# Pairing the score levels of a gated linear attention: levels 4 and 8, and levels 16 and 32, as one TensorE step each

### Which function is being tuned?

```python
# q, k, v, f_logit: [4, 8, 768, 48]
f = sigmoid(f_logit)
for t in range(768):
    state = f[t, :, None] * state + outer(k[t], v[t])
    y[t] = q[t] @ state
x = heads joined: [4, 768, 384]
u = x + (x.T @ U @ V).T                      # rank 32
x2 = u + relu(u @ w_ch1) @ w_ch2             # 384 -> 1536 -> 384
h = relu(x2 @ w_in)                          # 384 -> 1024
out = (h * sigmoid(conv3(h))) @ w_out        # 1024 -> 384
```

### What does the change do?

For the nine later duos, levels st = 2 and 3 (halves of 4 and 8) are made in one TensorE step, in the slot of st = 3, and levels 4 and 5 (halves of 16 and 32) in one step, in the slot of st = 5. The second level of a step has its own q and k: q in `gates[0]` (whose values are used up by then), k in `near_p`. VectorE and GpSimd write the halves that they scale there, and ScalarE copies the other halves from `q_t` and `k_t`. In PSUM the second level lies 32 columns beside the first. The load of the next duo's gates moves from st = 1 to st = 5. The first three duos keep their order.

```diff
+PAIR_ENDS = (LEVELS - 3, LEVELS - 1)
 def on_pe(n, st):
-    return n < DUOS or st >= 2
+    return n < DUOS or st in PAIR_ENDS
...
+def besides(n, st):
+    return 2 * (n - DUOS) + st // 2
...
+        def q_at(n, st):
+            return gates[0] if near(n) and st in (LEVELS - 3, LEVELS - 2) else q_t[q_of(n)]
+        def k_at(n, st):
+            return near_p if near(n) and st in (LEVELS - 3, LEVELS - 2) else k_t[set_of(n)]
...
             def load_f(n):
                 if set_before(n) is None:
                     sp.wait_ge(cleared_k, 2 * n + 1)
+                elif n > DUOS:
+                    sp.wait_ge(level_done, levels(n - 1, LEVELS - 1))
...
-                        elif st == 1:
+                        elif st == LEVELS - 1:
                             load_f(n)
...
-                if st < LEVELS:
+                if near(n) and st < LEVELS:
+                    if st == PAIR_ENDS[0]:
+                        pe.wait_ge(x_copied, copies(set_before(n)))
+                    else:
+                        pe.wait_ge(level_taken, taken(n, PAIR_ENDS[0]))
+                    for level in (st - 1, st):
+                        c, half = 1 << level, 32 * (level - st + 1)
+                        pe.wait_ge(k_ready, gated(n, level - 1))
+                        pe.wait_ge(q_ready, scaled(n, level - 1))
+                        if level == st:
+                            pe.wait_ge(q_beside, besides(n, st))
+                            pe.wait_ge(k_beside, besides(n, st))
+                        for u in range(2):
+                            for r in range(PAIRS):
+                                for par, ch in QUADRANTS:
+                                    rows, o, first, g = slice(C * par, C * par + D), C * ch, at(u, r, ch), u * PAIRS + r
+                                    moving = split_blocks(q_at(n, level)[rows, first:first + C], c)[:, :, 1, :]
+                                    mm = pe.matmul(banks[o:o + C - c, par, g * C + half:g * C + half + 32],
+                                                   k_at(n, level)[rows, first:first + C - c],
+                                                   moving, start=True, stop=True, skip_group_check=True)
+                    mm.then_inc(level_done, 1)
+                elif st < LEVELS:
...
+            def copy_beside(n, st):
+                c = 1 << st
+                act.wait_ge(q_ready, scaled(n, st - 1))
+                act.wait_ge(k_ready, gated(n, st - 1))
+                nc.scalar.copy(split_blocks(q_at(n, st + 1)[0:PR, :], c)[:, :, 0, :],
+                               split_blocks(q_at(n, st)[0:PR, :], c)[:, :, 0, :]).then_inc(q_beside, 1)
+                if st == 2:
+                    act.wait_ge(near_summed, near_step(n, NEAR_STEPS - 1))
+                nc.scalar.copy(split_blocks(k_at(n, st + 1)[0:PR, :], c)[:, :, 1, :],
+                               split_blocks(k_at(n, st)[0:PR, :], c)[:, :, 1, :]).then_inc(k_beside, 1)
             def attention(n, st):
-                if st == LEVELS - 2 and not by_vector(n, st):
+                if near(n) and st in (2, LEVELS - 2):
+                    copy_beside(n, st)
+                elif st == LEVELS - 2 and not by_vector(n, st):
...
+            def paired_levels(n, st):
+                c = 1 << st
+                if st in PAIR_ENDS:
+                    dve.wait_ge(level_done, levels(n, st))
+                dve.wait_ge(q_ready, scaled(n, st - 1))
+                products_made(dve, n, st)
+                old, new = q_at(n, st)[0:PR, :], q_at(n, st if st in PAIR_ENDS else st + 1)[0:PR, :]
+                nc.vector.tensor_tensor(split_blocks(new, c)[:, :, 1, :], split_blocks(old, c)[:, :, 1, :],
+                                        block_product(products(gates[0], blocks[0], st), c, 0), ALU.mult).then_inc(q_ready, 1)
+                if st == PAIR_ENDS[0]:
+                    take_scores(n, st - 1).then_inc(level_taken, 1)
+                    merge_products(n, st)
+                    dve.wait_ge(level_taken, taken(n, st - 1))
+                    take_scores(n, st, C // 2).then_inc(level_taken, 1)
+                    return
+                merge_products(n, st)
+                if st == PAIR_ENDS[1]:
+                    dve.wait_ge(level_taken, taken(n, PAIR_ENDS[0]))
+                    take_scores(n, st - 1).then_inc(level_taken, 1)
...
-                k, ends = k_t[i][0:PR, :], products(gates[i], blocks[i], st)
+                old, ends = k_at(n, st)[0:PR, :], products(gates[i], blocks[i], st)
+                new = k_at(n, st + 1)[0:PR, :] if near(n) and st in (2, LEVELS - 2) else old
...
+                    elif st == 2:
+                        pool.wait_ge(near_summed, near_step(n, NEAR_STEPS - 1))
...
-                    nc.gpsimd.tensor_tensor(view, view, gated_by, ALU.mult).then_inc(k_ready, 1)
+                    made = view if new is old else split_blocks(new, c)[:, :, 0, :]
+                    nc.gpsimd.tensor_tensor(made, view, gated_by, ALU.mult).then_inc(k_ready, 1)
```

More of the change, by code:

```diff
@@ L206 @@
 SCALED_AT = numbered(lambda t: t[0] == "att" and t[2] < LEVELS)
-TAKEN_AT = numbered(lambda t: t[0] == "att" and t[2] >= 0 and by_vector(t[1], t[2]) and on_pe(t[1], t[2]))
+TAKEN_AT = numbered(lambda t: t[0] == "att" and (t[2] in (2, *PAIR_ENDS) if t[1] >= DUOS else t[2] >= 0 and by_vector(t[1], t[2])))
 QUARTER_AT = numbered(lambda t: t[0] == "att" and t[2] == LEVELS - 2 and not by_vector(t[1], t[2]))
@@ L458, in bass_gla_lowrank_mix_ffn_gated_conv_ffn @@
         near_half = sem("near_half")
+        q_beside, k_beside = sem("q_beside"), sem("k_beside")
         near_moved, near_added, near_taken = sem("near_moved"), sem("near_added"), sem("near_taken")
@@ L736, in attention @@
                     own_sums(range(2))
-                if st < LEVELS:
+                if near(n) and st < LEVELS:
[20 more added lines that the diff above has]
+                elif st < LEVELS:
                     c = 1 << st
-                    if near(n) and st == 2:
-                        pe.wait_ge(x_copied, copies(set_before(n)))
                     if (n, st) != (0, 0):
@@ L744, in attention @@
                         pe.wait_ge(q_ready, scaled(n, st - 1))
-                        if not on_pe(n, st - 1):
-                            pass
-                        elif by_vector(n, st - 1):
+                        if by_vector(n, st - 1):
                             pe.wait_ge(level_taken, taken(n, st - 1))
@@ L1036, in attention @@
                     act.wait_ge(level_done, levels(n, st))
-                    if by_vector(n, st - 1):
-                        act.wait_ge(level_taken, taken(n, st - 1))
+                    if near(n):
+                        act.wait_ge(level_taken, taken(n, st))
                     else:
                         act.wait_ge(quarters_taken, quarters(n))
+                    first = C // 2 if near(n) else 0
                     for half in range(2):
@@ L1044, in attention @@
                             scores[set_of(n)][rows, :].rearrange("p (g two c) -> p g two c", two=2, c=C // 2)[:, :, 1, :],
-                            banks.rearrange("p b (g x) -> p (b g) x", x=C)[rows, :, 0:C // 2]).then_inc(last_taken, 1)
+                            banks.rearrange("p b (g x) -> p (b g) x", x=C)[rows, :, first:first + C // 2]).then_inc(last_taken, 1)
                 elif st == T:
@@ L1211, in constants, with take_scores @@
                 nc.vector.tensor_tensor(first[:, :, 1], odd, pair, ALU.add).then_inc(masks_ready, 1)
-            def take_scores(n, st):
+            def take_scores(n, st, first=0):
                 banks, sc = duo_banks[set_of(n)], scores[set_of(n)]
@@ L1216, in take_scores @@
                 if st == 0:
-                    nc.vector.copy_predicated(
+                    return nc.vector.copy_predicated(
                         sc[:].rearrange("p (g m two) -> p g m two", g=BLOCKS, two=2),
                         first_mask[:].rearrange("p (o m two) -> p o m two", o=1, two=2).broadcast_to([P, BLOCKS, 32, 2]),
-                        from_psum.rearrange("p g (two m) -> p g m two", two=2)).then_inc(level_taken, 1)
-                    return
+                        from_psum.rearrange("p g (two m) -> p g m two", two=2))
                 c = 1 << st
-                nc.vector.copy_predicated(
+                return nc.vector.copy_predicated(
                     sc[:].rearrange("p (g n two c) -> p g n two c", g=BLOCKS, two=2, c=c)[:, :, :, 1, :],
@@ L1226, in take_scores @@
                         [P, BLOCKS, C // (2 * c), c]),
-                    from_psum[:, :, 0:32].rearrange("p g (n c) -> p g n c", c=c)).then_inc(level_taken, 1)
+                    from_psum[:, :, first:first + 32].rearrange("p g (n c) -> p g n c", c=c))
             def update_states(n, ccs):
@@ L1312, in take_near @@
                 dve.wait_ge(near_added, near_duos(n))
-                dve.wait_ge(level_taken, taken(n, LEVELS - 2))
```

(26 more changed lines are left out.)

### What did one profiled run look like?

The page is one execution under the profiler, slowest core; times in us unless marked ns, Lnnn a source line. Parts: engine busy times, 40 slices in busy tenths (PEclk is TensorE's granted clock), DMA queues, the critical chain, the costliest instruction groups (busy, mean ns, idle before and its releaser), DMA issues.

```text
span 685.7 us, 20255 instructions
## 1 busy us (share of the span) xinstructions
PE 657.0 (96%) x8860; PEld 623.4 (91%) x8860; DVE 452.8 (66%) x729; ACT 284.7 (42%) x580; POOL 314.7 (46%) x262
## 2 busy tenths in 40 slices
PE   3897999999999999999999999999999999999998
PEld 2785789899999899999999899999999899999997
DVE  6988687786877765767777876666786641212654
ACT  2145634442567522123367532213367541112674
POOL 6573874783742442652653353461763220030522
PEclk9999999999999999999999999999999999999999
DMA  8422542522101210202101120300101010000010
GB/s 189 124 78 58 150 141 83 148 58 72 28 2 58 59 52 25 71 6 59 39 2 59 48 63 2 93 6 25 28 2 36 2 37 0 1 1 1 0 36 35
DMA packets 28169, 33.93 MB, mean 49 GB/s; under 512 B 9040, under 2 KB 21072, under 8 KB 28080
## 3 DMA queue, kind: packets, MB, share of 16 engines
q1 hardware_dynamic: 26864, 30.66, 16.8%
q10 hardware_dynamic: 1216, 1.97, 1.2%
HBM read 27.31 MB, written 4.72 MB: 47 GB/s over the span
## 4 chain that ended last, share of the span: by engine, by line
PE 81%; DVE 8%; POOL 3%; issue 3%; ACT 2%; DMA 1%; SPq 0%; DVEq 0%; ACTq 0%; POOLq 0%
PE acc L913 8%; PE acc L918 7%; PE acc L914 7%; PE hb L894 7%; PE hb L895 7%; PE hb L896 7%; PE att L762 5%; PE hb L933 4%; PE hb L935 4%; PE hb L934 4%; PE acc L953 4%; PE acc L954 4%; PE acc L961 4%; PE att L811 3%; DMA k_t<-in_kT_dram 1%
## 5 line engine op out<-in xcount | busy, mean ns | idle before, releaser
L1106 ACT ACTIVATE r_hi<-hb 128x386 fp32r<-128x386 f32 (+1 forms) x96 | 47.2, 492 | 227.6 <-PE hb L896 227.6
L1494 DVE SCALAR_TENSOR_TENSOR r_lo<-hb,r_hi 128x386 fp32r<-128x386 f32 (+1 forms) x96 | 52.6, 551 | 116.9 <-ACT r_hi L1106 116.8
L1652 POOL TENSOR_TENSOR r_lo<-conv,r_hi 128x384 fp32r<-128x384 f32 x64 | 65.2, 1018 | 133.2 <-ACT r_hi L1121 133.1
L1600 POOL TENSOR_TENSOR k_t<-k_t,blocks 112x512 f32<-112x512 f32 x60 | 81.9, 1367 | 63.3 <-PE att L762 54.9
L913 PE MATMUL acc<-r_hi,w_ch_hi 128*128 128x386 f32 (+1 forms) x288 | 101.8, 353 | 1.6 <-DVE x L1502 1.6
L1519 DVE SCALAR_TENSOR_TENSOR conv<-hb,convw,conv 128x384 f32<-128x384 f32 x128 | 78.9, 616 | 35.2 <-ACT conv L1138 32.4
L894 PE MATMUL hb<-u_hi,w_ch_hi 128*128 128x386 f32 (+1 forms) x288 | 98.2, 341 | 0.0
L895 PE MATMUL hb<-u_hi,w_ch_lo 128*128 128x386 f32 (+1 forms) x288 | 97.9, 340 | 0.0
L896 PE MATMUL hb<-u_lo,w_ch_hi 128*128 128x386 f32 (+1 forms) x288 | 97.4, 338 | 0.0
L914 PE MATMUL acc<-r_hi,w_ch_lo 128*128 128x386 f32 (+1 forms) x288 | 97.3, 338 | 0.0
L953 PE MATMUL acc<-w_out_hi,r_hi 128*128 128x384 f32 x191 | 66.4, 348 | 0.0
(11 more groups left out here) (186 smaller groups left out, 1324.1 us busy)
## 6 DMA issues: line engine op xcount, KB each, us to landing
v_p<-in_vn_dram SPq DMA_DIRECT2D x12, 384.0 KB, 3.7
out_dram<-ostage SPq DMA_DIRECT2D x23, 192.0 KB, 2.0
gates<-in_fT_dram SPq DMA_DIRECT2D x20, 192.0 KB, 3.6
q_t<-in_qT_dram SPq DMA_DIRECT2D x20, 192.0 KB, 3.7
k_t<-in_kT_dram SPq DMA_DIRECT2D x20, 192.0 KB, 3.5
ostage<-in_w_ch_dram SPq DMA_DIRECT2D x14, 192.0 KB, 3.4
conv<-in_w_ch_dram SPq DMA_DIRECT2D x10, 192.0 KB, 3.5
ostage<-in_w_out_dram SPq DMA_DIRECT2D x5, 192.0 KB, 3.8
```

The lines of the kernel that those rows point to most:

```text
L1600: nc.gpsimd.tensor_tensor(view, view, gated_by, ALU.mult).then_inc(k_ready, 1)
```

### What were the times without the change?

| | before |
|---|---|
| time, median of 3 | 687.68 us |
| the profiled execution's own time | 687.51 us |
| its span | 685.7 us |
| granted TensorE clock, mean | 0.997 |
| PE (matmul) busy | 657.0 us, 96% |
| PEld (weight load) busy | 623.4 us, 91% |
| DVE (VectorE) busy | 452.8 us, 66% |
| ACT (ScalarE) busy | 284.7 us, 42% |
| POOL (GpSimd) busy | 314.7 us, 46% |
| PE's share of the chain that ended last | 81% |

### Faster or slower?

Run time went up by 1.0%.

The changed kernel takes 693.91 us, the median of four runs (693.26 to 696.39), beside 687.53 us for the kernel before (685.41 to 689.33). The ratio is 1.0102 (95% interval 1.0078 to 1.0126): slower by 1%, 6.4 us. The prediction was 683.3 us, in a range of 681.5 to 686.3.

A forecast was written before the change was run, and what follows sets the result against it. TensorE was taken to bound the kernel, so only shortening its own sequence counts: 0.24 x 18, put at 4.4 us, off the kernel before (687.53 us measured), with no time charged for additions, forecast 683.3 us, range 681.5 to 686.3.

The forecast's parts named there:

- What the merges give back: TensorE, nine pairs: 18 small-tile entries and exits go, each giving back 0.20 to 0.33 us; 4.4 us taken in all.
- the list of what the change adds: 36 ScalarE copies, about 22 us on an engine 42% busy; gates loaded five slots later; possibly a double burst per slot.
- double bursts: TensorE slots: one slot may hold a double burst after the change; listed as added, with no time of its own.
- The q and k products keep a slot of lead, as before: Scaled q and k feeding TensorE's level steps: claimed ready a slot ahead, as before; no time given.
- The way to the other side: Gated and earlier FFN: paired copies delay ScalarE's cast, TensorE stalls 0.57 us in 18 steps, 693.6 us; slower 0.10.
- The gates' later load: Gates load five slots later but still some two slots ahead of their sigmoid; no time given.

### Why was the prediction wrong?

**What the merges give back was about right.** The prediction took 0.24 us for each of 18 merges, 4.4 us, from the gaps at the entry to and exit from small tiles. (0.24 x 18 is 4.3.) Lined up slot by slot, the two traces show 0.20 to 0.31 us for a merge of levels 4 and 8, in eight of nine duos, and 0.20 us for each of 16 and 32: 4.0 us in all. With the order of the two score takes turned round (the best version, below), making levels 4 and 8 apart again cost 2.7 us, near the 2.8 of 9 x 0.31 that was expected; that is luck in part, since the traces show 2.4 us for the merges, 1.9 us of new TensorE waits in the first two duos and 0.7 us less at the batch ends. The Trainium skill, "TensorEngine Tiling (Array Packing)", Key Properties, says that changing the tiling mode drains the engine; the traces agree with that in kind, with 0.33 us of overhead for one burst between FFN matmuls, and none seen at the border between two levels of one burst.

**The step that failed** is the list of what the change adds (36 ScalarE copies, a later load of gates, double bursts), which ends with "The q and k products keep a slot of lead, as before". It put the scores' way out of PSUM at nothing: the takes of the scores had no term. ScalarE's copies of level 32's scores waited for VectorE's take of level 16's scores before and after the change, but the line went from `act.wait_ge(level_taken, taken(n, st - 1))` to `taken(n, st)` (the part of the diff that is printed leaves it out). This take is now the last thing that VectorE does in the same slot, behind two convolution taps of the FFN, the scaling of q and a product of gates. Before, level 16 was taken one slot earlier, 4.2 us ahead of the copies in the step that was looked at. The runs showed 28.7 us of waiting there in place of nothing. The sentence on the products holds in eight of nine duos; in the very first, TensorE waits 0.96 us in the middle of the double burst for the scaled q, and the first merge gives nothing.

**The main cause.** ScalarE stands at its copies of level 32's scores for 28.7 us in all, waiting for VectorE's take of level 16's (nine times, up to 3.4 us), where it stood 1.2 us, for TensorE, before the change, and what is queued behind the copies is late too: in one step the FFN's cast started 4.50 us after the first tap instead of 1.66. When ScalarE copied level 32 first and VectorE took level 16 after it, with all copies and both double bursts kept, the kernel took 684.46 us instead of 693.91, faster than the kernel before (ratio 0.9928, interval 0.991 to 0.9946). When the kernel before was given nothing but such a stall (its score copies also wait for VectorE's product of gates, 21.8 us in all), it took 693.49 us instead of 688.1. That run shows the cost of a stall by itself, not the same places: the part borders cost it 0.2 us, and the transposes and batch ends the most.

**Where the stall reaches TensorE.** ScalarE is busy 44% of the span, and most of the 28.7 us costs nothing. It costs in few places. In the six duos in the first FFN the transposes come a slot after the copies, and each slot lost about 0.56 us: 3.4 us together; with the order turned for these six alone the kernel took 690.27 us. In the three duos in the second FFN the lateness goes round between ScalarE (activations, cast) and VectorE (taps, product), until TensorE needs an accumulator that ScalarE has yet to copy out at the border of the two halves of the output (1.5, 1.8 and 1.7 us) or reaches the end of the batch (1.2 and 0.9 us): 7.1 us; with the order turned for these three alone it took 687.48 us, and 0.8 us of the 7.1 stayed, at the batch ends.

**The way to the other side** that the prediction named had nearly the right time, 693.6 us, and the wrong reason: a stall of TensorE by one copy in each of 18 steps. With each copy cut to its first block the kernel still took 691.62 us. The copies did make the stall dearer at the part borders, where 3.7 of 5.0 us went when they were cut, so they are a second cause of some 2 us that acts mainly together with the first: with the order turned, whole copies and cut ones differ by 1.0 us (684.46 and 683.43), which the noise between jobs can make. They are near the limit, though. Made twice, they cost 5.4 us even with the order turned.

**The gates' later load** was judged rightly as harmless: the version with the order turned keeps it, and no wait on it is among TensorE's or ScalarE's larger ones. That double bursts as such harm the FFN is ruled out by the same kernel.

**Confidence.** Faster by over 0.3% had a chance of 0.76, slower 0.10. The 0.76 rested on TensorE's side being well measured, and only one mechanism was priced against it. Of the new waits in the diff, only those on TensorE were counted; the one that decided stands in ScalarE's part. The waits read from the kernel before left out one of 0.8 us on the tile `rstack`, which is the same after the change and decides nothing. What stays open: the wait on the x2 sum grew by 0.7 us in the changed kernel's profiled execution and by -0.2 to +0.3 in the others, and no run shows why. How much of the batch end's remaining 0.41 us could be had by moving work there was not tried.

### What carries over to other kernels?

When a step is merged with its neighbour, go through every consumer of both, not only through the engine that does the merged step: a wait that used to be met a slot earlier now falls into the slot itself, and what the waiting engine has queued behind it is late too, as ScalarE's cast was here. For each wait ask what the releasing engine has ahead of it in its own queue, and let the engine that is ready first go first; turning two score takes round was worth 9.5 us here (693.91 to 684.46), over twice the 4.0 us of all the merges. An engine busy 44% on average can have no room in one stage: test it there, by a copy made twice or a wait put in alone.

### What was not expected of the hardware?

Two bursts of 64 small matmuls of different heights (60 and 56 stationary columns) joined without a gap, although TensorE met four semaphore waits between them: the second began 0.90 us after the first, while an FFN matmul after a burst came 0.11 us late (0.28 instead of 0.17 from start to start). Waits that are already met cost nothing that these traces show, in the middle of a burst either; one that was not met, in the very first duo, cost 0.96 us.

The same stall cost very differently by where it fell. 2.4 us on ScalarE nine times cost the kernel before about 5.4 us; the view names only four TensorE waits on these copies, 2.8 us at the transposes, and the rest appears under other names. The copies of q and k cost nothing at the part borders without the stall, and 3.7 of 5.0 us with it.
